# A new search by candidate rows, the state decay on ScalarE, and the fixed FFN weights split in round 0

### Which function is being tuned?

```python
def _attn_ref(q, k, v, alpha):            # 4 x 8 heads, 768 positions, head size 48
    for t in range(S):
        state = alpha[:, :, t, :, None] * state + einsum('bhd,bhe->bhde', k[:, :, t], v[:, :, t])
        y[:, :, t] = einsum('bhd,bhde->bhe', q[:, :, t], state)

def _moe_ref(x, w_gate, w1, w2):          # 3072 tokens of 384; 8 experts, 384 tokens each
    order = argsort(-(x @ w_gate).flatten())
    # greedy: best (token, expert) pair first; a token is given once, an expert takes 384
    for e in range(8):
        out[mask_e] = relu(x[mask_e] @ w1[e]) @ w2[e]      # 384 -> 1024 -> 384

def _moe2_ref(x, w_in, w_out):            # 384 -> 2048 -> 384, the same for all tokens
    r = relu(x @ w_in)
    return (r * r) @ w_out
```

### What does the change do?

The fixed pieces are no longer loaded in attention. They are loaded behind expert 0's six pieces, in the order w_in, w_out alternately, and split inside FFN round 0: nine of them one per block over the first nine blocks, three at the blocks up2 3, 4 and 5. TensorE waits for the piece it needs in the fixed layers. For this, round 0 is written out of the loop on ScalarE and GpSimd, and attention's batches are written out on all engines. The state decay goes to ScalarE as four multiplications by a column. In the search the comparison tiles become TensorE's stationary operand, so that counts arrive with a candidate in each partition; the two halves of a comparison become two thirds and one third; the addition that made the candidates is folded into the comparison; and one exchange between VectorE and TensorE at the end of each round is gone.

```diff
-    HANDS = STEPS * 2 + 4
+    HANDS = STEPS * 2 + 3
+    FIRST = NT * 2 // 3
...
+    FIX_AT = {g: g for g in range(PC_FIX - SLOTS)}
+    FIX_AT.update({ORDER.index(("up2", 3 + n)): PC_FIX - SLOTS + n for n in range(SLOTS)})
...
+            def load_fixed(n):
+
+                need(sp, s_whi, PC_EXP + n - SLOTS + 1)
+                if n < SLOTS:
+                    need(sp, s_wlo, PC_EXP - SLOTS + n + 1)
+                else:
+                    need(sp, s_fix, n - SLOTS + 1)
+                flat = (w_in, w_out)[n % 2].rearrange("p a n -> p (a n)")
+                sp.dma_start(raw[:, n % SLOTS, :], flat[:, n // 2 * PIECE:(n // 2 + 1) * PIECE]).then_inc(s_raw[n % SLOTS], 16)
...
             load_expert(0)
+            for n in range(PC_FIX):
+                load_fixed(n)
...
-            def next_state(b, c):
-
-                need(pool, s_t, b * KV + c + 1)
-                need(pool, s_y, b * NC + c)
-                gp.tensor_tensor(state[:, (c + 1) % 2], state_t[:],
-                                 by_pair(rest[:, (c + 1) % 2])[:, :, 0:1].to_broadcast([R, NP, R]), ALU.mult
-                                 ).then_inc(s_state, 1)
...
             def ffn(r, more):
+                first = isinstance(r, int) and r == 0
                 for g, (what, m) in enumerate(ORDER):
+                    if first and g in FIX_AT:
+                        low_fixed(FIX_AT[g])
...
+            def next_state(b, c):
+
+                need(act, s_t, b * KV + c + 1)
+                need(act, s_y, b * NC + c)
+                need(act, s_rest, b * NC + c + 2)
+                for p in range(NP):
+                    last = sc.mul(state[:, (c + 1) % 2, p], state_t[:, p], rest[:, (c + 1) % 2, p * G:p * G + 1])
+                last.then_inc(s_state, 1)
...
             def ffn(r, more):
+                first = isinstance(r, int) and r == 0
                 for g, (what, m) in enumerate(ORDER):
+                    if first and g in FIX_AT:
+                        high_fixed(FIX_AT[g])
...
-                for tiles, signal in ((slice(0, NT // 2), s_part), (slice(NT // 2, NT), s_dve)):
-                    V.tensor_tensor(ge[:, tiles, 0:cands], val[:, tiles].unsqueeze(2).to_broadcast([P, NT // 2, cands]),
-                                    cand[:, 0:cands].unsqueeze(1).to_broadcast([P, NT // 2, cands]), ALU.is_ge
-                                    ).then_inc(signal, 1)
+                for tiles, signal in ((slice(0, FIRST), s_part), (slice(FIRST, NT), s_dve)):
+                    n = tiles.stop - tiles.start
+                    of_token = val[:, tiles].unsqueeze(2).to_broadcast([P, n, cands])
+                    of_cand = cand[:, 0:cands].unsqueeze(1).to_broadcast([P, n, cands])
+                    if t % HALF_STEPS == 0:
+                        V.tensor_tensor(ge[:, tiles, 0:cands], of_token, of_cand, ALU.is_ge).then_inc(signal, 1)
+                    else:
+                        V.scalar_tensor_tensor(ge[:, tiles, 0:cands], of_token, rise[:], of_cand,
+                                               ALU.subtract, ALU.is_ge).then_inc(signal, 1)
...
-                    V.tensor_scalar(meets[:, 0:CANDS[t]], count_ps[0:E, 0:CANDS[t]], room[:], GAPS[t],
-                                    ALU.is_ge, ALU.mult).then_inc(s_dve, 1)
+                    half = t // HALF_STEPS
+                    V.scalar_tensor_tensor(meets[:], count_ps[:, 0:E], over[:, half:half + 1], room[:],
+                                           ALU.add, ALU.is_ge).then_inc(s_dve, 1)
...
-                    then(r, V.tensor_scalar(hits[:, 0:CANDS[t]], route_ps[:, 0:CANDS[t]], GAPS[t], 0.0, ALU.min, ALU.add,
-                                            accum_out=rise[:]))
+                    then(r, V.tensor_reduce(rise[:], route_ps[:, 0:E], AX.X, ALU.max))
...
-                        last = T.matmul(count_ps[0:E, 0:cands], best[:, c, :], ge[:, c, 0:cands],
+                        last = T.matmul(count_ps[:, 0:E], ge[:, c, :], best[:, c, :],
...
-                    last = T.matmul(route_ps[:, 0:cands], ones[0:E, :], meets[:, 0:cands], start=True, stop=True)
+                    t = h // 2
+                    last = T.matmul(route_ps[:, 0:E], gap_of[:, t:t + 1].to_broadcast([P, P]), meets[:], start=True, stop=True)
...
-                    last = T.matmul(count_ps[0:E, 0:1], new_here[:], ones[:, 0:1], start=True, stop=True)
+                    last = T.matmul(count_ps[:, 0:E], ones[:], new_here[:], start=True, stop=True)
                 elif h == 2 * STEPS + 1:
-                    last = T.matmul(route_ps[:, 0:E], ones[0:E, :], full_diag[:], start=True, stop=True)
-                elif h == 2 * STEPS + 2:
...
                 def up2(m):
 
                     need(pe, s_free, r * UNITS + DB + FB1 + m + 1)
+                    pe.wait_ge(s_fix, piece_with(m, 0) + 1)
...
                     need(pe, s_sqlo, r * FB2 + m + 1)
+                    pe.wait_ge(s_fix, piece_with(m, 1) + 1)
...
-            pe.wait_ge(s_fix, PC_FIX)
```

More of the change, by code:

```diff
@@ L84, in gla_greedy_moe_ffn_kernel @@
     search_end = max(SERVE)
-    for h, place in enumerate((5, 8, 13, 26)):
+    for h, place in enumerate((5, 11, 24)):
         SERVE[search_end + place] = 2 * STEPS + h
@@ L144, in gla_greedy_moe_ffn_kernel @@
         cand = sb("cand", [P, NJ], fp32)
-        ge = sb("ge", [P, NT, NJ], bf16)
-        hits = sb("hits", [P, NJ], fp32)
-        next_cand = sb("next_cand", [P, NJ], fp32)
+        gap_of = sb("gap_of", [P, STEPS], bf16)
+        over = sb("over", [P, 2], fp32)
         rise = sb("rise", [P, 1], fp32)
[L149 to L152, removed]
+        meets = sb("meets", [P, E], bf16)
+        room = sb("room", [P, E], fp32)
         full_all = sb("full_all", [P, E], fp32)
         gone_e = sb("gone_e", [P, E], fp32)
-        mine = sb("mine", [P, NT], fp32)
         mine_b = sb("mine_b", [P, NT], bf16)
@@ L163, in gla_greedy_moe_ffn_kernel @@
         hot = sb("hot", [P, NT, P], bf16)
-        tie = hot[:, 0:2 * NT * E // P, :].rearrange("p a b -> p (a b)").bitcast(i32)
+        ge = hot
+        tie = sb("tie", [P, NT * E], i32)
         pay = sb("pay", [P, NT, TB, 2], bf16)
@@ L297, in piece_of @@
         def piece_of(n):
-            hi, lo, at = (wi_hi, wi_lo, n) if n < PC_IN else (wo_hi, wo_lo, n - PC_IN)
-            return hi[:, at * PIECE:(at + 1) * PIECE], lo[:, at * PIECE:(at + 1) * PIECE]
+            hi, lo = ((wi_hi, wi_lo), (wo_hi, wo_lo))[n % 2]
+            return hi[:, n // 2 * PIECE:(n // 2 + 1) * PIECE], lo[:, n // 2 * PIECE:(n // 2 + 1) * PIECE]
         def exp_piece_of(n):
@@ L309, in piece_with @@
             return 2 * (((m + 1) * DM - 1) // PIECE) + which
-        def fixed_at(b, c):
-            return c if isinstance(b, int) and b == B - 1 else None
-        assert PC_FIX >= NC + SLOTS and PC_FIX % SLOTS == 0 and PC_EXP % SLOTS == 0 and PC_EXP == 6
+        assert PC_IN == PC_OUT and PC_FIX % SLOTS == 0 and PC_EXP % SLOTS == 0 and PC_EXP == 6
         block = ctx.enter_context(nc.Block())
@@ L350, in _ @@
                         sp.dma_start(wg[H1 * hh:H1 * hh + D, :, 0:E], rows_g[hh]).then_inc(s_wg, 16)
[L352 to L358, removed]
             def turn(b):
@@ L365, in turn @@
                     store_rows(b, c)
[L366 to L373, removed]
+            for b in range(B):
                 turn(b)
-            turn(B - 1)
-            for n in range(NC + SLOTS, PC_FIX):
-                load_fixed(n)
             def load_expert(r):
@@ L386, in load_expert @@
                     flat = (w1, w2)[n % 2][bass.ds(e, 1)].rearrange("o p a n -> (o p) (a n)")
-                    need(sp, s_whi, PC_FIX + PC_EXP * r + n - SLOTS + 1)
-                    if isinstance(r, int) and r == 0 and n < SLOTS:
-                        need(sp, s_fix, PC_FIX - SLOTS + n + 1)
-                    else:
-                        need(sp, s_wlo, PC_EXP * r + n - SLOTS + 1)
+                    if isinstance(r, int) and r == 0:
+                        need(sp, s_whi, n - SLOTS + 1)
+                    else:
+                        need(sp, s_whi, PC_FIX + PC_EXP * r + n - SLOTS + 1)
+                        if n == 0:
+                            sp.wait_ge(s_fix, PC_FIX)
+                    need(sp, s_wlo, PC_EXP * r + n - SLOTS + 1)
                     sp.dma_start(raw[:, n % SLOTS, :], flat[:, n // 2 * PIECE:(n // 2 + 1) * PIECE]
                                  ).then_inc(s_raw[n % SLOTS], 16)
+            def load_fixed(n):
[6 more added lines that the diff above has]
+                sp.dma_start(raw[:, n % SLOTS, :], flat[:, n // 2 * PIECE:(n // 2 + 1) * PIECE]).then_inc(s_raw[n % SLOTS], 16)
             load_expert(0)
+            for n in range(PC_FIX):
+                load_fixed(n)
             with sp.Fori(1, E) as r:
@@ L435, in scale_k @@
                 gp.tensor_tensor(k_sb[:, c], k_sb[:, c], by_pair(rest[:, c % 2])[:, :, 1:G], ALU.mult).then_inc(s_k, 1)
-            def next_state(b, c):
```

(83 more changed lines are left out.)

31 lines of the change are left out of this document (7 added, 24 removed).

### Where does the old version spend its time?

The page is one execution under the profiler, slowest core; times in us unless marked ns, Lnnn a source line. Parts: engine busy times, 40 slices in busy tenths (PEclk is TensorE's granted clock), DMA queues, the critical chain, the costliest instruction groups (busy, mean ns, idle before and its releaser), DMA issues.

```text
span 910.4 us, 18812 instructions
## 1 busy us (share of the span) xinstructions
PE 833.1 (92%) x6640; PEld 781.2 (86%) x6640; DVE 584.5 (64%) x1256; ACT 286.6 (31%) x525; POOL 338.1 (37%) x290
## 2 busy tenths in 40 slices
PE   5999985325999999999999999999999999999995
PEld 4999974214989999999999999999988999999995
DVE  7999997877567657765766576657665852543210
ACT  2222334003134413432252225222612261353332
POOL 8888798301024203520251025112511350342233
PEclk9999998556999999999999999999999999999999
DMA  7786634112003200410130023002300230130000
GB/s 187 210 259 206 186 111 131 34 69 96 1 1 113 79 0 17 127 46 0 68 96 26 0 69 95 26 0 69 95 26 0 69 113 10 35 131 27 1 1 26
DMA packets 28293, 65.05 MB, mean 71 GB/s; under 512 B 5216, under 2 KB 11360, under 8 KB 28256
## 3 DMA queue, kind: packets, MB, share of 16 engines
q1 hardware_dynamic: 25184, 55.12, 19.8%
q0 software_dynamic: 3072, 9.44, 3.2%
HBM read 55.10 MB, written 9.44 MB: 71 GB/s over the span
## 4 chain that ended last, share of the span: by engine, by line
PE 86%; DVE 7%; POOL 3%; issue 2%; DMA 1%; ACT 0%; SPq 0%; DVEq 0%
PE bank L1035 17%; PE bank L1037 15%; PE bank L1036 15%; PE bank L1112 8%; PE bank L1113 7%; PE bank L1114 7%; PE bank L995 5%; PE bank L946 2%; PE bank L976 2%; PE bank L958 2%; PE bank L933 2%; DVE ge L742 1%; PE bank L966 1%; PE bank L1045 1%; PE bank L1018 1%
## 5 line engine op out<-in xcount | busy, mean ns | idle before, releaser
L497 POOL TENSOR_TENSOR h_lo<-sq_h,h_hi 128x384 fp32r<-128x384 f32 x128 | 141.1, 1102 | 457.5 <-ACT h_hi L600 457.5
L873 DVE SCALAR_TENSOR_TENSOR sq_h<-bank,relu_h 128x384 f32<-128x384 f32 x128 | 71.2, 556 | 126.7 <-ACT relu_h L595 121.9
L1035 PE MATMUL bank<-x_hi,wi_hi 128*128 128x384 f32 x384 | 132.4, 345 | 0.4 <-DVE x_lo L867 0.4
L1112 PE MATMUL bank<-wo_hi,h_hi 128*128 128x384 f32 x384 | 132.6, 345 | 0.0
L1037 PE MATMUL bank<-x_hi,wi_lo 128*128 128x384 f32 x384 | 129.6, 337 | 0.0
L1036 PE MATMUL bank<-x_lo,wi_hi 128*128 128x384 f32 x384 | 129.3, 337 | 0.0
L1113 PE MATMUL bank<-wo_lo,h_hi 128*128 128x384 f32 x384 | 129.1, 336 | 0.0
L1114 PE MATMUL bank<-wo_hi,h_lo 128*128 128x384 f32 x384 | 128.9, 336 | 0.0
L600 ACT CAST h_hi<-sq_h 128x384 fp32r<-128x384 f32 x128 | 66.0, 516 | 150.5 <-DVE sq_h L873 150.5
L595 ACT ACTIVATE relu_h<-bank 128x384 f32<-128x384 f32 x128 | 62.7, 490 | 98.2 <-PE bank L1037 98.2
L587 ACT ACTIVATE h_hi<-bank 128x384 fp32r<-128x384 f32 x64 | 31.6, 493 | 171.0 <-PE bank L1037 171.0
(11 more groups left out here) (163 smaller groups left out, 1657.8 us busy)
## 6 DMA issues: line engine op xcount, KB each, us to landing
raw<-in_w SPq DMA_DIRECT2D x48, 512.0 KB, 4.0
a_sb<-in_alpha SPq DMA_DIRECT2D x48, 96.8 KB, 2.6
k_sb<-in_k SPq DMA_DIRECT2D x48, 96.0 KB, 2.3
q_sb<-in_q SPq DMA_DIRECT2D x48, 96.0 KB, 2.4
v_sb<-in_v SPq DMA_DIRECT2D x24, 192.0 KB, 2.9
x_rows<-x_row SPq DMA_DIRECT2D x24, 192.0 KB, 2.5
raw<-in_w_in SPq DMA_DIRECT2D x6, 512.0 KB, 4.7
raw<-in_w_out SPq DMA_DIRECT2D x6, 512.0 KB, 3.8
```

Of the source, the lines that this page charges most:

```text
L497: gp.tensor_tensor(h_lo[:, (FB1 + m) % NB, :], sq_h[:, m % 2, :], h_hi[:, (FB1 + m) % NB, :].bitcast(fp32), ALU.subtract).then_inc(s_sqlo, 1)
L873: V.scalar_tensor_tensor(sq_h[:, m % 2, :], h_ps[(DB + FB1 + m) % NB][:, 0:CAP], 0.0, relu_h[:, m % 2, :], ALU.max, ALU.mult).then_inc(s_f ...
L1035: T.matmul(ps, w_hi, m_hi_, start=start, stop=False)
L1112: T.matmul(ps, h_hi[:, o, toks], wo_hi[:, cols], start=(m == 0), stop=False)
```

### How fast was the old version?

| what | before |
|---|---|
| time, median of three | 912.53 us |
| profiled execution, its span | 912.13 us, 910.4 us |
| busy: TensorE, VectorE, GpSimd, ScalarE | 833.1 (92%), 584.5 (64%), 338.1 (37%), 286.6 (31%) us |
| TensorE's pace in the first 16 chunks of attention | 5.56 us a chunk in most, 4.42 in the last of a batch |
| end of TensorE's work on the last chunk | 148.3 us |
| first matmul of FFN round 0 | 216.65 us |
| TensorE busy in 305 to 393, 393 to 481, 481 to 569 us | 88.00 of 88 us in each |
| granted TensorE clock, 60 to 120, 181 to 200, 300 to 320 us | 1.00, 0.50, 1.00 of full speed |
| one ScalarE copy of a piece; load of a piece of round 0 to its copy | 1.05 us; 3.6 us |

### What was predicted before the run?

Two serial stages precede eight FFN rounds bound by TensorE, busy without a gap at 88.0 us each. The sum was 912.5 - 7 - 9 - 7 - 5 + 8 = 892.5; predicted 892 us, 8 times in 10 between 883 and 902.

### Did it help?

Faster: a run takes 1.4% less time than it did.

The changed kernel takes 899.59 us (median of four, 897.77 to 902.30) against 912.89 (911.85 to 913.44) for the kernel before in the same series. The ratio is 0.9858, 95% interval 0.9831 to 0.9885: 13 us faster, where 20 had been forecast. The profiled execution took 899.07 us, its span is 897.4.

The account below looks back on a forecast made before the run.

Parts of the forecast that it names:

- The rounds, forecast at 5 us: FFN rounds: four cheaper counts and one exchange fewer give 0.7 to 0.9 us a round, over seven rounds 5 us.
- Attention, forecast at 7 us: Last eight attention chunks: without GpSimd's subtractions and with decay on ScalarE, about 43 us instead of 49.2, 7 us gained.
- The preparation, forecast at 9 us: Preparation of the search: five VectorE instructions, each stretched about 1.9 us while GpSimd splits fixed pieces, run unstretched; 9 us gained.
- The search of round 0, forecast at 7 us: Search before round 0: cheaper counts and no candidate addition give 0.7 us in each of 8 steps, plus one exchange; 7 us.
- Round 0, forecast to cost 8 us: FFN round 0: ScalarE's load waits and subtractions stretching VectorE make comparisons late and TensorE wait; 8 us lost, spread 3 to 18.

### Why the prediction held in the sum and not in its terms

The time was forecast at 892 us (883 to 902) and measured at 899.6. Direction and range were right, but the sum owes much to luck. Of its terms one was right, one came out right with a wrong breakdown, two were far too small, one came to nothing, and a stretch of 3.1 us had no term; the errors were +7.7, -12, +8.4 and +3.1 us and largely cancelled.

**The main cause of the gain** is the new search, above all the shape of its stationary operand. Rounds 1 to 5 went from 88.03 to 84.62 us each, 17.0 us in all; the search that stands alone gave some 4.5 us more, and the end of GpSimd's subtractions behind attention 9.6. With the comparison tile loaded as all its 128 columns, 24 tiles of count take 0.61 us; loaded as 63 columns they take 0.88, and TensorE pauses 0.1 us ahead of them. With only these loads narrowed to 63 and 31 columns the kernel took 919.8 us, 0.7% slower than before the change; in its profile, of a faster execution (911.2), a round takes 86.76 us, so that the shape of the counts accounts for 2.1 of the 3.4 us. The Trainium skill, "TensorE: Matmul & The Clock Gate", section "Weight-path perf modes — Fast Weight Load (FWL) and DoubleRow", says that the faster weight load is on when the number of weights is 128 and the input type isn't FP32. The trace agrees for the counts: with 8 moving columns, bf16 tiles of 128 columns are the fast ones (0.61 us for 24) and those of 63 and 31 the slow ones (0.88 and 0.69).

**The rounds, forecast at 5 us, gained 17.** The step compared the busy sums of two groups of matmuls (0.93 us for 24 tiles against 0.8) and so came to 0.7 to 0.9 us a round; it also took seven rounds, where six hold a search. Starts of FFN matmuls, from ahead of a count to behind it, show 1.12 us before and 0.79 after with 63 candidates, 0.96 and 0.79 with 31, and 0.39 and 0.22 for a reply. Four, four and eight of these make 3.4 us a round, as much as the period lost. One exchange fewer adds some 0.35 us, and the 24 matmuls that collect the tokens' numbers take 0.56 back (1.41 us instead of 0.85, with a wait for VectorE in them), so 0.3 us of the balance stay unexplained. I had taken the moving columns for the cost, and left out the pause ahead of an odd-shaped stationary operand and the eight replies. The replies' 0.17 us each were read from the two traces alone; their operand changed from 8 x 128 to 128 x 128, and no run took this back by itself.

**Attention, forecast at 7 us, gained nothing (+0.7).** The step was that GpSimd's subtractions no longer slow the last batch. That was right: its chunks went from 7.35 to 5.56 us. But the way was not only that GpSimd fell behind: beside a subtraction a scan of VectorE's took 3.89 us instead of 2.10, and with the decay on ScalarE and the subtractions put back the chunks were still 7.0 us apart. What the step left out is a new wait: the first scan of a batch waits for a decay on ScalarE that it doesn't need. TensorE stood 2.18, 1.80 and 1.79 us at the three batch ends, and these took 7.8 us more than before. With the wait moved back by one decay attention ended 5.7 us earlier and the kernel took 892.75 us. I had read the decay as harmless on ScalarE, which was busy for less than a third of the time, and not looked at what its semaphore newly held up.

**The stall costs twice.** Behind 1.8 to 2.2 us of standing TensorE was seen at 1.2 GHz: in one execution for 6.7 us at all three batch ends, which cost 3.2 us each, in the changed kernel's profile at one for 3.4 us, which cost 1.6, and in that of the kernel with the weights back in attention (892.7 us once, 901.1 to 902.2 four times) at none. I hold the spread of the changed kernel (897.8 to 902.3 us) and the second time of some of its relatives, some 9 us longer at a lower clock, for the same thing; that is inferred, since those executions have no trace. The two kernels with the wait shortened spread over 2.3 and 3.4 us; but one with the stall, that with ScalarE's copies behind the evictions, spread over no more than 3.9.

**The preparation, forecast at 9 us, gained 9.6.** The step, that five VectorE instructions no longer wait for GpSimd's subtractions, was right; with the weights back in attention and the rest of the change kept, the same stretch took 16.2 us instead of 7.1. The Trainium skill, "SBUF — State Buffer", section "Who interferes with whom", says that a VectorE instruction with two SBUF inputs contends with a GpSimd instruction that reads SBUF, and that the ports they share are an exclusive lock, where the order of issue decides who blocks. The trace agrees: the same instruction took 2.41 us beside the subtractions and 0.36 without.

**The search of round 0, forecast at 7 us, gained 6.6, in part by luck.** The step was 0.7 us in each of eight steps, and an exchange. The steps with 63 candidates went from 3.92 to 3.18 us, as forecast, those with 31 only from 2.70 to 2.42, and all eight gave 3.8 us. The missing 2.1 came from the first comparison, which no longer runs beside a subtraction (3.94 us before, 1.80 after, and 3.95 again with the weights back in attention): the preparation's cause, which the step hadn't counted. The rest, 0.7 us, came behind the steps.

**Round 0, forecast to cost 8 us, cost 16.4.** The step was that comparisons come late behind the subtractions; the mechanism was right, and the term was sized at half of what it cost. Nine subtractions of 2.4 to 3.3 us follow each other from 212 to 238 us, and each of a search step's two comparisons waits for one: a pair takes 5.2 to 5.9 us instead of 1.9. With subtractions of 8 columns round 0 took 89.4 us instead of 106.1, with all fixed pieces out of it 86.7, with ScalarE's copies behind the evictions 99.8. I had expected ScalarE's waits for loads and some late comparisons. In the profile the three steps of the search that met the nine subtractions made TensorE wait 7.3 us in three places, and four more waits of 4.9 us in all came between 260 and 281 us, beside and just behind the split of the last three pieces; TensorE stood 13.9 us in the round, against 2.0 before. The sum had no term for the clock. TensorE began the round at 1.2 GHz and stayed there for some 12.5 us (6.5 before), and it fell back to 1.2 GHz for some 3.4 us behind the waits of 3.44, 2.69 and 1.65 us. With the fixed pieces out of the round it was busy 84.8 us for the same matmuls, with them in it 92.2: 7.5 of the 19.5 us that they cost.

**The gather, not forecast, cost 3.1 us.** It takes 7.7 to 7.9 us before and with the weights back in attention, and 11.0 to 11.6 in every kernel with the weights in round 0, the one with subtractions of 8 columns among them. In the trace GpSimd issues the first row gather 0.9 us behind the indices instead of 0.3, its second and third take 1.6 and 2.0 us instead of 1.0, and the third now comes behind the first of three weight loads (193.1 us; issue 194.1) where it came ahead. Which of these matters was not tried.

**The move of the fixed weights lost about 3 us.** With the faulty wait shortened in both, the kernel took 892.75 us with the weights split in round 0, which it then enters 13.7 us earlier, and 889.02 with them split in attention. Round 0 takes 20.7 us more in the first one's profile, which is of its slowest execution (895.16), so the profiles differ by 7.0 us and the times by 3.3 to 3.7. In attention VectorE is nearly full (busy 38.9 of 40 us), in round 0 it isn't (18.1 of 27 us with the subtractions of 8 columns), but there TensorE waits for each comparison; the subtraction blocks VectorE in either.

### What carries over to other kernels?

To price work that sits between other matmuls, take the distance between the starts of the matmuls on either side of it, not the busy sum of its own group; and give a bf16 stationary operand its full 128 columns even where half of them are waste. Before moving a GpSimd instruction of two microseconds, list which VectorE instructions with two SBUF inputs will run beside it in the new place, scans among them: each can wait for a whole one. When an operation changes engine, look for the instructions that newly wait for it, and check that each waits for the last reader of its own buffer and for no later one. Where such waits make TensorE stand, add what its clock costs behind them.

### What did the runs show of the hardware that I had not expected?

- Twenty-four bf16 matmuls with 8 moving columns take 0.61 us with a stationary operand of 128 columns, 0.69 with 31 and 0.88 with 63; a wider load is the faster one. Ahead of the narrow ones, and before ahead of an operand of 8 rows by 128 columns, TensorE paused 0.1 us between FFN matmuls.
- TensorE standing for 1.8 to 2.2 us in a stage in which it was otherwise full was followed by 1.2 GHz in some places and not in others: in one trace at three of three (6.7 us each), in the changed kernel's at one (3.4 us), with the weights back in attention at none.
- A VectorE scan of 1.23 us took 3.42 beside a GpSimd subtraction of 2.35: the scan waited for the whole of it. A cast with one SBUF input was held up too: behind attention it took 2.29 us beside the subtractions, where a cast of the same size ahead of them took 0.26.
